# Attention's state read: 32 products of 64 columns become 8 of 256

### What does this kernel compute?

```python
B, H, S, Ns, D = (8, 8, 512, 32, 64)
scores = scale * x @ state.T          # a: softmax over the state's rows
xread = a @ state
scores2 = scale * state @ x.T         # a2: softmax over the tokens
sread = a2 @ x                        # per batch and head: 32 rows of 64
rows = concatenate([xread, sread], axis=2)
out = moe2(moe(rows))
```

### What does the change do?

`srow` has 128 partitions instead of 32. `read_state` takes a list of eight parts: two groups of four heads times four token blocks. A part multiplies all 128 columns of `a2T` of a group with the 256 columns of x of that group; of the 128 x 256 result, the four 32 x 64 blocks on the diagonal are the heads' results, the rest is not used. The first four parts stand ahead of the turning of the scores (before: two heads, eight products); one part stands ahead of each token block (before: eight, eight, four and four products). The copy takes all 128 partitions, and the two stores become four each, one for each diagonal block.

```diff
-        srow = sb("srow", [NS, DM], c=ab)
+        srow = sb("srow", [P, DM], c=ab)
...
-                sp.dma_start(stail[at:at + NS, NS * (b - 1) // P, :], srow[:]).then_inc(tail_loaded, 16)
-                sp.dma_start(rows_x[XT * P + NS * (b - 1) + 1:XT * P + NS * b + 1, :], srow[:]).then_inc(sr_stored, 16)
+                read = [srow[h * NS:(h + 1) * NS, :].rearrange("p (g h d) -> p g h d", g=2, d=D)[:, :, h, :] for h in range(GH)]
+                for h in range(GH):
+                    sp.dma_start(stail[at:at + NS, NS * (b - 1) // P, :].rearrange("p (g h d) -> p g h d", g=2, d=D)[:, :, h, :],
+                                 read[h]).then_inc(tail_loaded, 16)
+                for h in range(GH):
+                    sp.dma_start(rows_x[XT * P + NS * (b - 1) + 1:XT * P + NS * b + 1, :]
+                                 .rearrange("p (g h d) -> p g h d", g=2, d=D)[:, :, h, :], read[h]).then_inc(sr_stored, 16)
...
-                dve.tensor_copy(srow[:], ps_sr[0:NS, :]).then_inc(sr_copied, 1)
+                    dve.wait_ge(sr_stored, 16 * GH * (b - 1))
+                    dve.wait_ge(tail_loaded, 16 * GH * (b - 1))
+                dve.tensor_copy(srow[:], ps_sr[:]).then_inc(sr_copied, 1)
...
-            def read_state(b, par, heads, early):
-                for h in heads:
-                    if h == 0:
+            def read_state(b, par, parts, early):
+                for part in parts:
+                    g, cc = part // SC, part % SC
+                    if part == 0:
                         pe.wait_ge(tr_copied, 4 * b + 2)
                         if not early:
                             pe.wait_ge(sr_copied, b)
-                    for cc in range(SC):
-                        mm = pe.matmul(ps_sr[0:NS, h * D:(h + 1) * D],
-                                       a2T[:, h // GH, cc, (h % GH) * NS:(h % GH + 1) * NS],
-                                       xN[par][:, cc, h * D:(h + 1) * D], start=(cc == 0), stop=(cc == SC - 1))
-                    if h == H - 1:
+                    mm = pe.matmul(ps_sr[:, g * GH * D:(g + 1) * GH * D], a2T[:, g, cc, :],
+                                   xN[par][:, cc, g * GH * D:(g + 1) * GH * D], start=(cc == 0), stop=(cc == SC - 1))
+                    if part == 2 * SC - 1:
                         mm.then_inc(sr_ready, 1)
...
-                    read_state(b - 1, old_par, range(2), early)
+                    read_state(b - 1, old_par, range(SC), early)
                 if new:
                     turn_scores(b)
                 if old:
                     pe.wait_ge(stE_copied, b + 1 if new else b)
-                    for c, heads in enumerate(((2, 3), (4, 5), (6,), (7,))):
-                        read_state(b - 1, old_par, heads, early)
+                    for c, parts in enumerate(((4,), (5,), (6,), (7,))):
+                        read_state(b - 1, old_par, parts, early)
                         read_tokens(b - 1, old_par, c, early)
...
-            read_state(B - 1, 1, range(H // 2), False)
+            read_state(B - 1, 1, range(SC), False)
             for k in range(2, 4):
                 turn_probs(B - 1, 1, k, False)
-            read_state(B - 1, 1, range(H // 2, H), False)
+            read_state(B - 1, 1, range(SC, 2 * SC), False)
```

More of the change, by code:

```diff
@@ L844, in set_scatter @@
                 pool.wait_ge(scatter_set, s + 2)
-            pool.wait_ge(sr_stored, 16 * B)
+            pool.wait_ge(sr_stored, 16 * GH * B)
             for i in range(SC):
@@ L1025, in _ @@
                 x_squares(B - 1, c, False, junk_late)
-            act.wait_ge(tail_loaded, 16 * B)
+            act.wait_ge(tail_loaded, 16 * GH * B)
             for j in range(NT - XT):
@@ L1062, in _ @@
                 act.wait_ge(x_stored[i], 16 * B)
-            act.wait_ge(sr_stored, 16 * B)
+            act.wait_ge(sr_stored, 16 * GH * B)
             act.sem_inc(yrow_ready, 1)
@@ L1393, in copy_srow @@
                 if not early:
-                    dve.wait_ge(sr_stored, 16 * (b - 1))
-                    dve.wait_ge(tail_loaded, 16 * (b - 1))
-                dve.tensor_copy(srow[:], ps_sr[0:NS, :]).then_inc(sr_copied, 1)
+                    dve.wait_ge(sr_stored, 16 * GH * (b - 1))
+                    dve.wait_ge(tail_loaded, 16 * GH * (b - 1))
+                dve.tensor_copy(srow[:], ps_sr[:]).then_inc(sr_copied, 1)
             steps = [0]
@@ L1666, in _ @@
                 dve.wait_ge(x_stored[i], 16 * B)
-            dve.wait_ge(sr_stored, 16 * B)
+            dve.wait_ge(sr_stored, 16 * GH * B)
             def half_chunk(q, i, buf, half):
@@ L2179, in turn_tail @@
             def turn_tail(j):
-                pe.wait_ge(tail_loaded, 16 * (B - 1 + j))
+                pe.wait_ge(tail_loaded, 16 * GH * (B - 1 + j))
                 pe.wait_ge(s1_sub, B)
```

### Where does the old version spend its time?

The page is one execution under the profiler, slowest core; times in us unless marked ns, Lnnn a source line. Parts: engine busy times, 40 slices in busy tenths (PEclk is TensorE's granted clock), DMA queues, the critical chain, the costliest instruction groups (busy, mean ns, idle before and its releaser), DMA issues.

```text
span 1338.3 us, 27053 instructions
## 1 busy us (share of the span) xinstructions
PE 1294.3 (97%) x9044; PEld 1183.8 (88%) x9045; DVE 896.0 (67%) x1369; ACT 685.7 (51%) x1230; POOL 410.9 (31%) x392
## 2 busy tenths in 40 slices
PE   8999899999969999999899999999989999999988
PEld 7888688888858888888899999999989999999988
DVE  7899842227464625346788888888987676776765
ACT  6887621114232323225477676776765444544553
POOL 3564121112222211212101111011116556555553
PEclk9999999999989999999899999999999999999999
DMA  8884471115577716252443444534676444444341
GB/s 284 279 290 154 159 262 44 39 44 192 184 248 270 238 43 228 74 172 65 131 143 118 148 127 125 150 113 145 210 234 193 145 126 134 131 136 139 117 94 33
DMA packets 154796, 206.11 MB, mean 154 GB/s; under 512 B 25984, under 2 KB 102784, under 8 KB 154240
## 3 DMA queue, kind: packets, MB, share of 16 engines
q1 hardware_dynamic: 147488, 185.00, 43.5%
q0 software_dynamic: 6112, 19.93, 4.4%
q10 hardware_dynamic: 1152, 0.66, 0.2%
HBM read 133.46 MB, written 71.57 MB: 153 GB/s over the span
## 4 chain that ended last, share of the span: by engine, by line
PE 61%; DVE 14%; issue 12%; POOL 4%; DMA 4%; ACT 3%; SPq 1%; DVEq 1%; ACTq 0%; POOLq 0%
PE ps_p L407 9%; PE ps_p L409 9%; PE ps_p L408 9%; PE ps_y L407 5%; PE ps_h L407 5%; PE ps_h L409 5%; PE ps_h L408 5%; PE ps_y L408 4%; PE ps_y L409 4%; DVE a_lo L1766 4%; POOL gs L875 3%; PE ps_hT L2219 2%; ACT a_hi L1160 2%; DVE a L1521 1%; PE ps_xT L2213 1%
## 5 line engine op out<-in xcount | busy, mean ns | idle before, releaser
L407 PE MATMUL ps_p<-w_hi,a_hi 128*128 128x256 f32 x952 | 268.6, 282 | 8.6 <-DVE a_lo L1766 6.4
L409 PE MATMUL ps_p<-w_hi,a_lo 128*128 128x256 f32 x952 | 267.8, 281 | 0.0
L407 PE MATMUL ps_p<-b_hi,w_hi 128*128 128x272 f32 x896 | 260.0, 290 | 7.7 <-DVE b_lo L1749 5.2
L408 PE MATMUL ps_p<-w_lo,a_hi 128*128 128x256 f32 x952 | 267.0, 280 | 0.0
L409 PE MATMUL ps_p<-b_hi,w_lo 128*128 128x272 f32 x896 | 260.0, 290 | 0.0
L408 PE MATMUL ps_p<-b_lo,w_hi 128*128 128x272 f32 x896 | 259.6, 290 | 0.0
L407 PEld LDWEIGHTS ps_p<-w_hi,a_hi 128*128 128x128 f32 x952 | 179.5, 189 | 11.0 <-DVE a_lo L1766 9.3
L408 PEld LDWEIGHTS ps_p<-w_lo,a_hi 128*128 128x128 f32 x952 | 179.8, 189 | 0.0
L409 PEld LDWEIGHTS ps_p<-w_hi,a_lo 128*128 128x128 f32 x952 | 179.8, 189 | 0.0
L407 PEld LDWEIGHTS ps_p<-b_hi,w_hi 128*128 128x128 f32 x896 | 170.4, 190 | 9.1 <-DVE b_lo L1749 5.9
L408 PEld LDWEIGHTS ps_p<-b_lo,w_hi 128*128 128x128 f32 x896 | 170.5, 190 | 0.0
(11 more groups left out here) (279 smaller groups left out, 2642.3 us busy)
## 6 DMA issues: line engine op xcount, KB each, us to landing
acts<-gb SPq DMA_DIRECT2D x128, 272.0 KB, 2.1
stage<-in_moe_w SPq DMA_DIRECT2D x32, 1024.0 KB, 5.4
gq<-acts SPq DMA_DIRECT2D x64, 512.0 KB, 4.8
xN_all<-in_xN SPq DMA_DIRECT2D x8, 1024.0 KB, 6.0
rows_x<-xrow SPq DMA_DIRECT2D x32, 256.0 KB, 2.8
out_rows<-orow SPq DMA_DIRECT2D x16, 512.0 KB, 5.7
yz<-rows_y SPq DMA_DIRECT2D x30, 256.0 KB
xs_all<-in_xT SPq DMA_DIRECT2D x7, 1024.0 KB, 6.7
```

The source lines that it names most:

```text
L407: pe.matmul(out, s_hi, m_hi, start=start, stop=False, skip_group_check=resumed)
L408: pe.matmul(out, s_hi, m_lo, start=False, stop=False, skip_group_check=resumed)
L409: return pe.matmul(out, s_lo, m_hi, start=False, stop=stop, skip_group_check=resumed)
```

### What were the times without the change?

| | |
|---|---|
| time, median of 3 runs | 1339.39 us (1339.25 to 1341.37) |
| the profiled execution: time / span | 1340.09 us / 1338.3 us |
| TensorE busy (share of the span) | 1294.3 us (97%) |
| VectorE busy | 896.0 us (67%) |
| ScalarE busy | 685.7 us (51%) |
| GpSimd busy | 410.9 us (31%) |
| granted TensorE clock, mean share of full speed | 0.992 |

### What happened to the run time?

Change in run time: +0.38%.

The changed kernel takes 1344.85 us (median of 20 runs, 1339.92 to 1351.26) against 1340.39 us (20 runs, 1337.94 to 1342.70) for the kernel before: the ratio is 1.0038, 95% interval [1.0028, 1.0048]. It is slower, by more than was forecast, and its runs spread over 11.3 us instead of 4.8.

The account below looks back on a forecast made before the run. Attention was taken as a relay of waits through TensorE, then VectorE, not bound by one engine. Turns 2, 3, 5 +1.2, turn 1 -0.2, turn 7 +0.7, tail +0.3: +2.0 us, 1341.4 us, range 1339.7 to 1343.5.

Parts of the forecast that it names:

- the gain of 0.55 us a batch on TensorE: State reads in the attention: eight wide products need 3.5 us instead of 4.05, saving TensorE 0.55 us a batch.
- the tail: Last batch: eight state-row stores instead of two may make the turning of the second tail tile wait some 0.3 us.
- The size of the wide products: State reads ahead of the turning of the scores: four products of 256 columns need 1.74 us.
- The 0.72 us of later turning: Scores turned 0.72 us later in seven turns; +0.4 each in turns 2, 3, 5, 0 in 4, 6, +0.72 in 7.
- The form: Turns 2, 3 and 5: VectorE's normalization of a2 would end 0.69 us after GpSimd's cast, not 0.28; +0.4 us each.
- The strongest rival: Attention: 0.72 us passes whole through five turns, 3.6 us, with the tail 1343.3 us; slower in general had chance 0.32.

### Why was the prediction wrong, and what of it held?

**The measured outcome has two causes of about the same size, and TensorE's clock is the one that was left out.** The kernel lost 4.5 us, 1344.85 against 1340.39. By a straight line through time and mean clock of the 30 runs of the changed kernel, an estimate, it would take 1342.9 us at the mean clock of the kernel before: about 2.5 us are a longer chain of waits, and about 2 us are a lower clock. The prediction had 2.0 us for the first and nothing for the second. Its forecast of 1341.4 us also stood on a median of three runs of the kernel before, 1339.39 us, 1.0 us under that of twenty.

The wide products give TensorE less to do in each of the eight turns of the attention (one batch, some 15 us), but nothing on which the chain waits comes earlier. So TensorE waits 1.65 to 1.75 us for VectorE's a2, the normalized second softmax, ahead of turns 3 to 6 (3, 4 and 6 in an execution without a fall of the clock), where it waited 0.26 to 0.51, and in part of the turns, in part of the executions, its granted clock then falls to 1.2 GHz for some 3.5 us. The chain runs through TensorE's scores just there, and each fall adds about 1.4 us: the same program has turns of 16.63 and 16.75 us with the fall and of 15.20 and 15.29 us without. With the idle time filled by products that nobody reads, and only the width of the products left of the change, the kernel took 1342.7 us instead of 1346.6 and its mean clock went from 0.986 to the 0.991 of the kernel before. The Trainium skill, TensorE: Matmul & The Clock Gate, section "Part 1: The HAM clock gate", says that the clock has two levels and follows how busy TensorE has been; the trace agrees, with 0.50 and 1.00 in stretches of a microsecond and other values only where the level changes. Its section "A second HAM failure mode: psum-queue depth-cycling" tells of another kernel in which short, frequent idle times between groups of products make the clock swing. The trace agrees in part: here the idle times come once in a turn, and the clock fell after some of them only.

**The step that failed: the gain of 0.55 us a batch on TensorE was taken as harmless.** The prediction saw that TensorE saves this time and that the chain doesn't shorten by it, and went on as if time saved off the chain were worth nothing and cost nothing. It priced every later product at the full clock. The gain was mis-sized, too: in turns 2 to 7 TensorE was busy for 88.26 us before and for 81.14 us in an execution of the changed kernel without a fall of the clock, 1.2 us a turn, so that it had twice the forecast time to stand idle. The range, up to 1343.5 us, held the cost of the chain alone; the median was 1344.85.

**The second term that failed: the tail.** 0.3 us was forecast for the last batch's four stores. Without a fall of the clock the second tail tile is turned 14.14 us after the last turn's probabilities (139.70 less 125.56), against 12.26 before: 1.9 us more, 0.97 of which is waiting for the stores. That the stores alone cost it isn't shown: with two of them again, behind four small copies in place of one, this time was 14.37 us and the kernel no faster (1346.5 us). What the rest of it is wasn't taken apart.

**The size of the wide products: right where it was priced.** 1.74 us was forecast for the four ahead of the turning of the scores, from idle products of 128 columns; the chain has 1.73.

**The 0.72 us of later turning, mostly swallowed by VectorE's wait for GpSimd: right in sum, by luck, not in its parts.** Forecast up to the last turn's turning of the probabilities: 1.7 us in all (-0.2 in turn 1, +0.4 in turns 2, 3 and 5, +0.7 in turn 7). In the execution of the changed kernel without a fall of the clock this turning comes at 125.56 us against 123.91, which is 1.65 later; but the turns gave +0.5, 0, +0.2, 0, +0.6, 0 and +0.3. The form was as foretold: the normalization ends 0.68 us behind GpSimd's cast, where it ended 0.28 behind it. Turn 1 loses because it, too, waits for VectorE at its end (1.15 us of idle time), where the kernel before was bound by TensorE.

**The strongest rival: nearer to the median, but not in the way it was argued.** It was put at 1343.3 us, with the later turning passed on whole, 3.6 us. The turns lost 1.65 us without a fall of the clock, not 3.6. And with only two wide products ahead of the turning, turn 3 began before that of the kernel before (48.41 against 48.87 us), and the kernel still took 1346.5.

**What stays open.** Why the clock falls in one execution and not in another of the same program, after the same idle time of 1.74 us, is not shown. Nor is what part of the 2.6 us that stay with only the width left and the idle time filled is the fill's own delay (1.67 us in one turn of its profile) and what part the tail (2.4 us longer there than before). How much of the attention's delay reaches the end in a single execution isn't exact either, since all kernels have further falls of the clock near 390 and 645 us, of a length that varies: 3.56 us at the end of the attention were 1.6 us of span in the execution without a fall there.

### What carries over to other kernels?

Work taken from an engine that isn't the limit of its stage need not be free when that engine is TensorE: ask how long it will now stand still, and whether the chain uses it right after. Compare the granted clock of short stretches and the spread of the runs, not only busy times: here a median that moved together with a spread twice as wide came with a lower mean clock. Filling the idle time with products that nobody reads is a quick test of it, and its overshoot must be counted.

### What did the runs show of the hardware that was not expected?

- After 1.65 to 1.97 us of idle time TensorE's clock can fall to 1.2 GHz though it has been at work again for 1.7 us: the idle time ended at 49.38 us, the clock fell at about 51.1 and rose at about 54.5. After idle times of 1.75 and 1.65 us, ahead of turns 5 and 6 of the same execution, it didn't fall. In the kernel with only the width left it fell after 1.08 us of idle time and, one turn later, not after 1.96.
- VectorE's copy of 128 partitions out of the matmul accumulators takes no longer than that of 32 (0.68 and 0.67 us for 512 columns), while four copies of 32 partitions by 128 columns take 1.17 us together.
